# Half slots of a two-layer MoE: the turns of h placed amid the two products, ScalarE's copies in another order

## What was changed

The marks of `mm1` keep their number and change their order. `relu_half` on ScalarE does Relu and copy of piece 0, and then Relu and copy of piece 1, where it did both Relus and then both copies. On TensorE the first turn of h and the transposes of the next rows stand in the middle of piece 1 of the first product (ahead of its chunk c = 2), and the second turn of h stands ahead of chunk c = 1 of the second product. Before, all eight transposes stood between the two products.

```diff
                 def relu_half(i):
                     for k in range(2):
-                        act.wait_ge(L.mm1, MARKS * i + (k + 1 + FIRST))
+                        act.wait_ge(L.mm1, MARKS * i + (3 * k + 1 + FIRST))
                         nc.scalar.activation(h_tok[:, k * WIN:(k + 1) * WIN], banks[k][:, 0:WIN],
                                              ACT.Relu).then_inc(L.h, 1)
-                    for k in range(2):
-
-                        act.wait_ge(L.mm1, MARKS * i + (2 * k + 4 + FIRST))
+                        act.wait_ge(L.mm1, MARKS * i + (3 * k + 3 + FIRST))
                         act.wait_ge(L.mm2, i + FIRST)
                         nc.scalar.activation(h_t[:, 2 * k:2 * k + 2, :].rearrange("p c t -> p (c t)"),
                                              banks[2 + k][:, 0:WIN], ACT.Copy).then_inc(L.h, 1)
...
-                def first_half(i, w1):
+                def first_half(i, w1, amid):
 
                     pe.wait_ge(L.xt, i + (1 + FIRST))
                     for k in range(2):
                         for c in range(KC):
+                            if k == 1 and c == KC // 2:
+                                amid(i)
                             for g in range(2):
...
+                def turn_and_next_x(i):
+                    h_turn(i, 0)
+                    next_x(L, i + 1)
+
                 def h_turn(i, k):
 
-                    pe.wait_ge(L.h, PIECES * i + (k + 1 + FIRST))
+                    pe.wait_ge(L.h, PIECES * i + (2 * k + 1 + FIRST))
...
+                        if c == 1:
+                            h_turn(i, 1)
                         if c % 2 == 0:
-                            pe.wait_ge(L.h, PIECES * i + (c // 2 + 3 + FIRST))
+                            pe.wait_ge(L.h, PIECES * i + (c + 2 + FIRST))
...
                     with pe.Fori(mid, end) as i:
-                        first_half(i, w1)
-                        h_turn(i, 0)
-                        next_x(L, i + 1)
-                        h_turn(i, 1)
+                        first_half(i, w1, turn_and_next_x)
                         second_half(i, w2, e)
```

## The computation

```python
# layer 1; layer 2 is the same with cosine routing and no output gate
for e in range(8):
    mask = e_idx == e
    h = np.maximum(x[mask] @ w1[e], 0.0)      # rows x 512 @ 512 x 1024
    ye = h @ w2[e]                            # rows x 1024 @ 1024 x 512
    out[mask] = gate_w[mask, None] * eom[mask, e, None] * ye
```

## Baseline

| what | value |
|---|---|
| median of 3 runs | 1040.67 us |
| the profiled execution: time / span | 1041.09 / 1039.4 us |
| granted TensorE clock | 0.995 |
| PE matmul busy | 1002.2 us, 96% of the span |
| PE weight load busy | 715.0 us, 69% |
| DVE busy | 597.2 us, 57% |
| ACT busy | 351.1 us, 34% |
| chain that ended last | PE 89%, DVE 6%, issue 2% |
| L1677, first product of half slots | 672 matmul records (480 + 192), median 379 ns |
| L1685, turns of h | 84 matmul records, 21 half slots of 4 |

### Its profile

The page is one execution under the profiler, slowest core; times in us unless marked ns, Lnnn a source line. Parts: engine busy times, 40 slices in busy tenths (PEclk is TensorE's granted clock), DMA queues, the critical chain, the costliest instruction groups (busy, mean ns, idle before and its releaser), DMA issues.

```text
span 1039.4 us, 24773 instructions
## 1 busy us (share of the span) xinstructions
PE 1002.2 (96%) x6922; PEld 715.0 (69%) x6922; DVE 597.2 (57%) x2649; ACT 351.1 (34%) x1151; POOL 187.6 (18%) x390
## 2 busy tenths in 40 slices
PE   3999999999999999999999999999999999999994
PEld 2888888877666757675767676766767666676772
DVE  5788888857586776668575658533343333324232
ACT  3877777743232222223222222112121212212111
POOL 1122222222122221222121222211111111111011
PEclk9999999999999999999999999999999999999997
DMA  8976658764142515151515150546533335111110
GB/s 173 227 168 154 153 143 233 274 254 129 43 150 83 195 54 191 43 192 51 187 42 196 42 199 29 148 140 207 193 114 124 120 123 202 44 33 36 41 41 14
DMA packets 123518, 134.65 MB, mean 130 GB/s; under 512 B 82220, under 2 KB 82220, under 8 KB 123312
## 3 DMA queue, kind: packets, MB, share of 16 engines
q1 hardware_dynamic: 93408, 54.42, 20.2%
q10 hardware_dynamic: 22368, 57.75, 15.8%
q0 software_dynamic: 7664, 21.56, 5.8%
HBM read 105.55 MB, written 26.92 MB: 127 GB/s over the span
## 4 chain that ended last, share of the span: by engine, by line
PE 89%; DVE 6%; issue 2%; DMA 1%; POOL 0%; ACT 0%; DVEq 0%; SPq 0%; POOLq 0%; ACTq 0%
PE bank L1565 29%; PE bank L1575 27%; PE bank L1450 10%; PE bank L1701 5%; PE bank L1677 5%; PE bank L1502 5%; PE bank L1541 4%; DVE k_t L1386 1%; PE bank L1468 1%; DVE q_t L1386 1%; PE bank L1685 1%; DVE neg_s L1386 1%; PE bank L1624 1%; DMA kv<-in_k_dram 1%; PE bank L1623 1%
## 5 line engine op out<-in xcount | busy, mean ns | idle before, releaser
L1565 PEld LDWEIGHTS bank<-x_gt,w_sb 128*128 128x128 f32 x1856 | 210.3, 192 | 8.1 <-issue 8.0
L1565 PE MATMUL bank<-x_gt,w_sb 128*128 128x128 f32 x1856 | 214.3, 276 | 0.0
L1575 PE MATMUL bank<-w_sb,h_t 128*128 128x512 f32 x464 | 204.4, 593 | 0.7 <-issue 0.7
L784 POOL TENSOR_TENSOR pad_p<-zeros 128x1 f32<-128x1 f32 x159 | 37.7, 237 | 778.7 <-DVE y_two L1360 235.5
L1575 PEld LDWEIGHTS bank<-w_sb,h_t 128*128 128x128 f32 x464 | 85.8, 190 | 97.0 <-issue 97.0
L1013 ACT ACTIVATE h_t<-bank 128x256 f32<-128x256 f32 x168 | 62.2, 383 | 264.2 <-PE bank L1565 242.8
L1565 PEld LDWEIGHTS bank<-x_gt,kv 128*128 128x128 f32 x832 | 94.3, 192 | 4.1 <-issue 4.0
L1565 PE MATMUL bank<-x_gt,kv 128*128 128x128 f32 x832 | 95.8, 276 | 0.0
L1575 PE MATMUL bank<-kv,h_t 128*128 128x512 f32 x208 | 91.7, 593 | 0.0
L1355 DVE CAST sidx<-r 128x1 int32<-128x1 f32 x31 | 4.8, 153 | 144.9 <-PE bank L1575 117.3
L1050 ACT ACTIVATE y_two<-y_two 128x512 f32<-128x512 f32 x32 | 20.2, 630 | 181.6 <-DVE y_two L1360 154.3
(11 more groups left out here) (208 smaller groups left out, 1428.8 us busy)
## 6 DMA issues: line engine op xcount, KB each, us to landing
w_sb<-in_moe_w_dram ACTq DMA_DIRECT2D x18, 2048.0 KB, 14.3
kv<-in_moe_w_dram ACTq DMA_DIRECT2D x8, 2048.0 KB, 12.1
x_g<-bins SPq DMA_DIRECT2D x120, 133.0 KB, 2.7
w_sb<-in_moe_w_dram SPq DMA_DIRECT2D x4, 2048.0 KB, 13.2
q_in<-in_q_dram SPq DMA_DIRECT2D x24, 256.0 KB, 4.0
kv<-in_k_dram SPq DMA_DIRECT2D x24, 256.0 KB, 4.7
kv<-in_v_dram SPq DMA_DIRECT2D x24, 256.0 KB, 3.4
kv<-in_moe_w_dram SPq DMA_DIRECT2D x2, 2048.0 KB, 16.5
```

The lines of the kernel that those rows point to most:

```text
L784: return nc.gpsimd.tensor_tensor(pad_p[:, at:at + 1], zeros[:, 0:1], zeros[:, 0:1], ALU.add)
L1565: m_ = T.matmul(banks[k][:, f * P:(f + 1) * P], w1[:, c * FF + at:c * FF + at + P], x_gt[:, c, :], start=(c == 0), stop=(c == KC - 1))
L1575: m_ = T.matmul(banks[4][:, :], h_t[:, c, :], w2[:, c * DM:(c + 1) * DM], start=(c == 0), stop=(c == FC - 1))
```

## Timing with the edit

New time over old: 1.0036, so close to no change.

The changed kernel takes 1044.71 us (median of 8 runs) against 1041.10 us for the kernel before on the same chips: a ratio of 1.0036, 95% interval 1.0027 to 1.0045. It is slower by 3.6 us. 1045.5 us had been predicted. One of the 8 runs of the changed kernel took 2657.04 us and counts as slow; the ratio goes by the seven fast ones (1044.30 to 1044.94 us).

A forecast was written before the change was run, and what follows sets the result against it. TensorE was taken to bound the kernel where the change acts. Layout changes of 0.37 us less part of a 0.17 us wait left 0.23 us, times 21 half slots 4.8 us slower: 1045.5 us, between 1039.0 and 1049.0.

The forecast's parts named there:

- A change of layout costs time: On TensorE, weight loads between 128x64 and 128x128 wait for the running matmul's end; a second trip adds 0.37 us a half slot.
- leaving the second product: Going from the second product's 128x64 tiles to the 128x128 turn of h amid it: 0.22 us lost on TensorE.
- coming back: Returning from the short 128x128 transposes to the product's 128x64 tiles: 0.15 us lost on TensorE.
- The wait for ScalarE: Ahead of the second product: 0.17 us for the copy of h, 21 times, 3.5 us in sum, hidden by the change.
- The count: All 21 half slots of both layers pay 0.23 us each.
- an added cost may be absorbed there: In the first layer VectorE's hot vector ends 13 waits, so an added cost may be partly absorbed; given no size.
- The sum: Over the kernel: 21 half slots times 0.23 us is 4.8 us slower, 1045.5 us.

## Review

### Why the direction and the time were right, and which terms were not

A half slot holds at most 64 rows; its two matrix products use 128x64 tiles of the array, and its intermediate result h is turned by transposes, two at a time, which use 128x128. The change put the first turn of h and the next rows' transposes into the first product and the second turn into the second product, to hide 0.17 us ahead of the second product. It made the kernel 3.6 us slower (1044.71 against 1041.10 us, ratio 1.0036, 1.0027 to 1.0045). The cause: each trip from one layout to the other and back costs TensorE 0.30 us; a half slot made one trip before and makes two now, and the 10 half slots of the second layer pay for it in full (8.22 us before, 8.51 after).

- **A change of layout costs time: right, and shown by itself; its price was put too high.** Predicted were 0.22 us for leaving the second product and 0.15 for coming back, 0.37 together, and 0.30 came. The part too high is the leaving: in the kernel after, 1.72 us of matmuls (two pairs of 0.43 and one of 0.86) take 1.87 us from the load at 942.52 to that of the next turn at 944.39, so 0.15. An extra 256-column matmul amid the second product lengthened a half slot by 0.42 us as a pair of 128x64 tiles and by 0.77 us as one 128x128 tile, so 0.35 us for two changes. With one, two and three trips the slot took 8.22, 8.51 and 8.81 us. Four transposes amid the 128x128 product of the second layer's full slots (128 rows each) cost nothing (ratio 1.0001, 0.9992 to 1.0010), so it is the layout and not the interruption. The Trainium skill, "TensorEngine Tiling (Array Packing)", section Key Properties, says that changing the tiling mode drains TensorE. The traces agree: at such a change the next weight load comes 0.96 us after the last one, not at the product's 0.43.

- **The wait for ScalarE: mis-sized.** Of the 0.17 us, which the profile puts down to ScalarE's copy, a part was counted as won back, which brought 0.37 down to 0.23 us a slot. None was: 0.14 us a slot had been reckoned as won. ScalarE's copy had ended 0.09 us before the load (at 940.37, the load at 940.46), and the profile put the whole idle time down to it. The same 0.17 us stands in the kernel after at both returns to 128x64, there with no engine named. An extra 128x128 matmul put between the second turn and the second product, which gives ScalarE 0.43 us more, lengthened the slot by its full 0.43 us; a real wait would have swallowed 0.17 of it. So a half slot of the second layer lost 0.30 us where 0.23 was predicted.

- **The count: wrong, and the other way.** The sum took all 21 half slots. It had noted that VectorE's hot vector bounds slots of the first layer and that an added cost may be absorbed there, and left that out of the sum. With the change in the first layer's 11 half slots alone the kernel took 0.6 us more (ratio 1.0004, 0.9995 to 1.0013), with the change in the second layer's 10 alone 3.0 us more (ratio 1.0030, 1.0019 to 1.0041), which is 10 times 0.30. The hot vector is what VectorE's scoring of a slot ends with and what the last product of the next slot needs. In a pair of half slots of the first layer the second had been waiting for it; the pair took 18.44 instead of 18.36 us. Part of that wait moved: 1.10 us at the slot's end are gone, but its first turn of h now waits 0.86 us, where it was 0.21, for a Relu that ScalarE does only behind work held up by VectorE. That VectorE is what absorbs it is read from the traces; no kernel with a faster VectorE was run.

- **The sum: near in part by luck.** 21 times 0.23 gives 4.8 us and 10 times 0.30 plus 0.6 gives 3.6. The price of the trip (0.37 for 0.30) and the count (21 slots for 10 and a little) were too high, the wait won back (0.14 for nothing) made the loss too small; the errors partly cancel, and the forecast was nearer than its steps were.

- **Why both turns had to move, once one did.** With the second turn alone moved the kernel took 1047.60 us, because the second product then really waits for ScalarE's copy (0.35 us idle, 0.17 before). With the first turn and the rows alone moved it took 1055.17 us, since the second turn waits 0.55 us for its Relu. The change avoids both waits; what it can't avoid is the second trip.

### What to carry to other kernels

Group operations by the layout of the array: count the changes between 128x64 and 128x128 on TensorE's critical path, at 0.15 to 0.18 us each here, before spreading transposes to hide another engine's latency. When the idle time in front of an operation is short and always the same, ask whether the named engine had really just ended, and test it with an operation of known length put into the gap: if all of its length shows, there was no wait. The other way is to look for the same change of operation at a place where nothing can be waited for. And read what a slot is worth stage by stage: the same edit cost 0.30 us a slot in one layer and about 0.05 in the other (0.6 us over 11 slots, within the noise).

### What the runs showed beside that

Two things had not been expected. Moving four transposes 3 to 4 us later in the full slots of both layers cost 7.3 us, 5.9 of them at one place: a late copy at the end of the first layer delayed GpSimd's early loads and behind them VectorE's vector, for which TensorE then waited 5.5 us. In the second layer alone the same move cost nothing. And an order that is harmless in one arrangement is not in another: ScalarE's two Relus ahead of its two copies cost nothing while the second turn stood between the products, and 0.18 us a slot once it was moved.

A turn of h in 128x64 tiles, which would need no change of layout, was not run. The Trainium skill, "TensorEngine Tiling (Array Packing)", section Restrictions, says that column tiling disables the transpose mode for float32 input; no run here shows it.
